# Slot tables of an expert layer: two first tiles instead of one for expert 1, and the tables computed a slot per partition

**Profile.** How to read it: one execution, slowest core, us unless ns; L and a number is a source line. 1 busy time by engine, 2 the same in 40 slices (tenths; PEclk the granted TensorE clock), 3 DMA queues, 4 the chain that set the end, 5 groups by cost and what they waited for, 6 DMA issues and landing times.

```text
span 1027.3 us, 19801 instructions
## 1 busy us (share of the span) xinstructions
PE 983.7 (96%) x5424; PEld 845.0 (82%) x5425; DVE 553.9 (54%) x1324; ACT 442.3 (43%) x1088; POOL 480.1 (47%) x560
## 2 busy tenths in 40 slices
PE   7999899999999999999999969999999999999994
PEld 6889799798998998989988758887878888887773
DVE  5667422425234234242246867766777777767672
ACT  6898633334333342342244333343434434434441
POOL 4666477756777788778635311212121121122121
PEclk9999899999999999999999989999999999999997
DMA  8999477959999999999425923978495959668111
GB/s 184 212 220 220 101 227 254 296 188 327 309 310 336 308 307 323 312 298 296 131 82 175 295 81 107 274 248 265 140 270 142 288 166 263 191 219 252 52 55 49
DMA packets 257486, 225.23 MB, mean 219 GB/s; under 512 B 84620, under 2 KB 189068, under 8 KB 257424
## 3 DMA queue, kind: packets, MB, share of 16 engines
q1 hardware_dynamic: 219344, 185.02, 60.9%
q0 software_dynamic: 9280, 28.62, 8.1%
q10 hardware_dynamic: 28800, 10.83, 4.7%
HBM read 140.68 MB, written 85.82 MB: 220 GB/s over the span
## 4 chain that ended last, share of the span: by engine, by line
PE 69%; DMA 7%; DVE 6%; issue 6%; ACT 5%; ACTq 3%; DVEq 1%; SPq 1%; POOL 1%; POOLq 0%
PE bank L1467 20%; PE bank L1484 19%; PE bank L1569 11%; PE bank L1561 10%; DMA part<-out,yrow 4%; ACT hq L903 3%; PE bank L1399 2%; DMA out<-y_sb,yrow 2%; ACTq L886 2%; DMA q_raw<-q 2%; PE bank L1421 1%; ACT he L912 1%; PE bank L1383 1%; PE bank L1509 1%; PE bank L1407 1%
## 5 line engine op out<-in xcount | busy, mean ns | idle before, releaser
L1569 PE MATMUL bank<-W,he 128*128 (+1 forms) x960 | 229.0, 394 | 8.1 <-DVE he L1204 7.7
L1561 PE MATMUL bank<-W,xe 128*128 (+1 forms) x960 | 227.9, 393 | 8.8 <-DVE xe L1174 8.8
L1569 PEld LDWEIGHTS bank<-W,he 128*128 128x128 f32 x960 | 179.0, 188 | 52.7 <-issue 13.3
L1561 PEld LDWEIGHTS bank<-W,xe 128*128 128x128 f32 x960 | 182.0, 190 | 48.0 <-issue 9.2
L1484 PE MATMUL bank<-W,gs 128*128 128x512 f32 x864 | 217.2, 395 | 0.0
L1467 PE MATMUL bank<-xs,W 128*128 128x384 f32 x832 | 203.9, 343 | 3.4 <-DVE xs L1081 1.7
L1484 PEld LDWEIGHTS bank<-W,gs 128*128 128x128 f32 x864 | 160.6, 188 | 30.9 <-DVE gs L1086 0.7
L744 POOL DMA_INDIRECT out<-y_sb,yrow x40 | 40.7, 1018 | 288.1 <-DVE y_sb L1212 281.3
L903 ACT ACTIVATE hq<-bank 32x256 f32<-32x256 f32 x320 | 119.8, 374 | 108.4 <-issue 99.3
L1467 PEld LDWEIGHTS bank<-xs,W 128*128 128x128 f32 x832 | 151.4, 191 | 11.1 <-issue 3.1
L644 POOL TENSOR_TENSOR raw<-raw,xT 128x512 fp32r<-128x512 f32 x112 | 145.2, 1296 | 9.0
(11 more groups left out here) (176 smaller groups left out, 1001.7 us busy)
## 6 DMA issues: line engine op xcount, KB each, us to landing
W<-split_weights SPq DMA_DIRECT2D x112, 512.0 KB
raw<-moe_w SPq DMA_DIRECT2D x128, 256.0 KB
split_weights<-xT SPq DMA_DIRECT2D x112, 256.0 KB, 4.0
split_weights<-raw SPq DMA_DIRECT2D x112, 256.0 KB
xg<-x_by_expert ACTq DMA_DIRECT2D x160, 64.0 KB
v_pairs<-v SPq DMA_DIRECT2D x16, 544.0 KB, 4.2
q_raw<-q SPq DMA_DIRECT2D x16, 288.0 KB, 3.7
out<-zeros SPq DMA_DIRECT2D x12, 384.0 KB
```

Source lines behind the costliest of these rows:

```text
L1561: ins = nc.tensor.matmul(h2_ps[par][:, f * 512:(f + 1) * 512], xe[par][:, xl, d * P:(d + 1) * P], weights(e, wl, d * FE + f * 512), start= ...
L1569: ins = nc.tensor.matmul(ye_ps[par][:], he[par][:, hl, c * P:(c + 1) * P], weights(e, wl, W1COLS + c * DM), start=(c == 0 and wl + hl == 0 ...
```

**Old kernel.**

| | us |
|---|---|
| median of 3 runs | 1027.08 |
| the runs | 1026.12, 1027.08, 1031.17 |
| the profiled execution, its own time | 1028.99 |
| its span in the profile | 1027.3 |
| PE busy | 983.7 (96% of the span) |
| DVE, ACT, POOL busy | 553.9, 442.3, 480.1 |

**Computes.**

```python
def _moe2_ref(x, w_gate, w_noise, noise, w1, w2):       # x (2304, 512), E = 8, F = 1024
    logits = x @ w_gate
    noise_scale = np.log1p(np.exp(x @ w_noise))
    noisy_logits = logits + noise_scale * noise
    top2 = np.argpartition(-noisy_logits, 2, axis=1)[:, :2]
    top2_l = np.take_along_axis(noisy_logits, top2, axis=1)
    top2_l = top2_l - top2_l.max(-1, keepdims=True)
    top2_w = np.exp(top2_l)
    top2_w /= top2_w.sum(-1, keepdims=True) + 1e-09
    for e in range(E):
        for k in range(2):
            mask = top2[:, k] == e
            h = np.maximum(x[mask] @ w1[e], 0.0)
            out[mask] += top2_w[mask, k, None] * (h @ w2[e])
```

**Modification.**

- EARLY becomes 5, and the new constant EARLY0 = 3 stands where EARLY - 1 stood: tiles 3 and 4 are both of expert 1, made by `set_early` from the rows of groups 0 to 4. Tiles 5 and 6 are then of expert 0, tiles 7 to 9 of expert 1, and from tile 10 on all is as before; there are still 40 tiles, and TABLE is 50.
- The tables: `count_tiles` keeps the first 13 instructions of `set_tables`. `set_columns` computes four values for each slot with the slot on the partition (1 to 32 elements a partition). On PE `spread_columns` multiplies each column, broadcast over 128 stationary columns, by the identity, which puts the 50 values in a row on every partition of bank 0. `set_tables` copies and compares them in four instructions.
- The order: `weigh` of the last group, and with it the group's scatter, comes later on DVE; tile 4 no longer waits for `routed` on any engine; the spread stands within down 2 on PE, after 2 of its 8 chunks; ACT loads tile 4 before `routed` and tile 5 after it; POOL gathers for tiles 3 and 4 before the scatter of tile 3; in the gather of tile 3 it waits for the scatters of tiles 0 to 2.
- The 50-entry constants that POOL made in the last MLP group become single columns.

```diff
-EARLY = 4
+EARLY = 5
+EARLY0 = 3
...
             def set_slot_consts():
...
-                nc.gpsimd.iota(count_to[:], [[1, TABLE]], base=0, channel_multiplier=0, allow_small_or_imprecise_dtypes=True).then_inc(slot_consts, 1)
-                nc.gpsimd.iota(slot_row[:], [[P, TABLE]], base=-EARLY * P, channel_multiplier=0, allow_small_or_imprecise_dtypes=True).then_inc(slot_consts, 1)
+                nc.gpsimd.iota(slot_row[:], [[0, 1]], base=-EARLY * P, channel_multiplier=P, allow_small_or_imprecise_dtypes=True).then_inc(slot_consts, 1)
...
-                if isinstance(j, int) and j == EARLY - 1:
+                if isinstance(j, int) and j == EARLY0:
                     for i in range(2):
-                        pool.wait_ge(y_scattered[i], (EARLY - 1 + 1 - i) // 2 * 16)
+                        pool.wait_ge(y_scattered[i], (EARLY0 + 1 - i) // 2 * 16)
...
             scatter_y(1, 1)
             scatter_y(2, 0)
             gather_part(3, 1)
+            gather_part(4, 0)
             scatter_y(3, 1)
+            scatter_y(4, 0)
             pool.wait_ge(routed, 1)
-            slot_tile(4, 0)
...
             load_x(3, 1)
             move_h(1, 1)
             high_of_h(1, 1)
+            act.wait_ge(meta_taken, 3)
+            load_x(4, 0)
             high_of_x(3, 1)
             move_h(2, 0)
             high_of_h(2, 0)
-
+            high_of_x(4, 0)
+            move_h(3, 1)
             act.wait_ge(routed, 1)
             act.wait_ge(x2_scattered, NG * KT * 16)
-            act.wait_ge(meta_taken, 3)
-            load_x(4, 0)
-            slot_tile(3, 1)
+            act.wait_ge(meta_taken, 4)
+            load_x(5, 1)
+            high_of_h(3, 1)
             slot_tile(4, 0)
...
                     dve.wait_ge(slotted, NG - 1)
-                    then(nc.vector.tensor_copy(early_end[:, some], base[:, 0:2]))
+                    nc.vector.tensor_copy(early_end[:, EARLY0 - 1:EARLY0 + 1], base[:, 0:2])
+                    nc.vector.tensor_copy(early_end[:, EARLY0 + 1:EARLY], base[:, 1:2])
+                    then(nc.vector.tensor_scalar(early_first[:, EARLY0 + 1:EARLY], regions[:, 1:2], float(P), base[:, 1:2], ALU.add, ALU.min))
...
-            def set_tables():
+            def count_tiles():
...
-                then(nc.vector.tensor_tensor(passed[:], end_e[:, None, :].to_broadcast([P, TABLE, E]),
-                                             count_to[:, :, None].to_broadcast([P, TABLE, E]), ALU.is_le))
...
+            def set_columns():
+
+                then(nc.vector.tensor_scalar(passed[:], end_e, lane[:], None, ALU.is_le))
+                then(nc.vector.tensor_tensor(stepped[:], passed[:, None, :].to_broadcast([P, 4, E]), steps[:], ALU.mult))
+                then(nc.vector.reduce_sum(sums[:], stepped[:], AX.X))
...
+                nc.vector.tensor_tensor(columns[:, 3:4], first_row[:], columns[:, 1:2], ALU.subtract).then_inc(columns_set, 1)
+
+            def set_tables():
+
+                dve.wait_ge(columns_spread, 1)
+                nc.vector.tensor_copy(tables[:].rearrange("p k j -> p (k j)"), spread_ps[:, 0:3 * TABLE])
+                then(nc.vector.tensor_scalar(valid[:], spread_ps[:, 3 * TABLE:4 * TABLE], lane[:], None, ALU.is_le))
                 nc.vector.tensor_scalar_mul(keep[:], valid[:], -1.0)
                 nc.vector.tensor_scalar(far[:], valid[:], -float(FAR), float(FAR), ALU.mult, ALU.add).then_inc(routed, 1)
...
             place(NG - 1)
+            split_tile_x(2, 0)
+            turn_h_banks(1, 1)
             weigh(NG - 1)
-            split_tile_x(2, 0)
-            turn_h(1, 1)
+            turn_h_moved(1)
+            count_tiles()
             low_of_h(1, 1)
             finish(0, 0)
             split_tile_x(3, 1)
             turn_h(2, 0)
+            turn_tile_x(4, 0)
+            take_meta(4, 0)
             low_of_h(2, 0)
+            low_of_x(4, 0)
+            set_columns()
+            finish(1, 1)
             set_tables()
-            finish(1, 1)
+            turn_h(3, 1)
+            low_of_h(3, 1)
+            finish(2, 0)
...
+            def spread_columns():
+
+                pe.wait_ge(columns_set, 2)
+                for k in range(4):
+                    ins = nc.tensor.matmul(spread_ps[:, k * TABLE:(k + 1) * TABLE], columns[:, k:k + 1].to_broadcast([P, P]), ident[:, 0:TABLE],
+                                           start=True, stop=True)
+                ins.then_inc(columns_spread, 1)
...
+                if isinstance(j, int) and j == 2:
+                    down_part(j, par, e, range(2))
+                    spread_columns()
+                    down_part(j, par, e, range(2, HC))
...
             expert_up(3, 1)
             expert_down(2, 0)
+            slot_tile(4, 0, False)
             pe.wait_ge(routed, 1)
-            slot_tile(4, 0, False)
```

More of the change, by code:

```diff
@@ L222, in build @@
         hq = sbc("hq", [P, FE // 2])
-        expert_of = sbc("expert_of", [P, TABLE], I32)
-        row_of = sbc("row_of", [P, TABLE], I32)
+        tables = sbc("tables", [P, 3, TABLE], I32)
+        expert_of, row_of, settled = tables[:, 0], tables[:, 1], tables[:, 2]
         ends = sbc("ends", [P, E], I32)
@@ L227, in build @@
         far = sbc("far", [P, TABLE], I32)
-        passed = sbc("passed", [P, TABLE, E])
-        stepped = sbc("stepped", [P, TABLE, E])
-        past = sbc("past", [P, TABLE])
-        row_f = sbc("row_f", [P, TABLE])
-        first_row = sbc("first_row", [P, TABLE])
-        first_slot = sbc("first_slot", [P, TABLE])
-        settled = sbc("settled", [P, TABLE], I32)
-        end_row = sbc("end_row", [P, TABLE])
-        valid = sbc("valid", [P, TABLE])
+        valid = sbc("valid", [P, TABLE])
+        passed = sbc("passed", [P, E])
+        stepped = sbc("stepped", [P, 4, E])
+        sums = sbc("sums", [P, 4])
+        columns = sbc("columns", [P, 4])
+        first_row = sbc("first_row", [P, 1])
+        end_row = sbc("end_row", [P, 1])
+        settled_i = sbc("settled_i", [P, 1], I32)
         skip_to(57408)
@@ L1230, in set_early @@
                 if second:
-                    nc.vector.scalar_tensor_tensor(out=regions[:, 0:2], in0=early_first[:, some], scalar=float(P), in1=early_end[:, some], op0=ALU.add, op1=ALU.min)
+                    newest = slice(EARLY0 - 1, EARLY, EARLY - EARLY0)
+                    nc.vector.scalar_tensor_tensor(out=regions[:, 0:2], in0=early_first[:, newest], scalar=float(P), in1=early_end[:, newest], op0=ALU.add, op1=ALU.min)
                 nc.vector.tensor_scalar_mul(early_keep[:, some], early_valid[:, some], -1.0)
@@ L1292, in set_tables @@
-                then(nc.vector.reduce_sum(first_slot[:], stepped[:], AX.X))
-                then(nc.vector.scalar_tensor_tensor(out=settled[:], in0=first_slot[:], scalar=float(EARLY), in1=odd[:, 0:TABLE], op0=ALU.add, op1=ALU.add))
-                then(nc.vector.tensor_single_scalar(settled[:], settled[:], 1, ALU.arith_shift_right))
-                nc.vector.tensor_scalar(settled[:], settled[:], 16.0, 16.0, ALU.mult, ALU.max)
-                then(nc.vector.tensor_tensor(stepped[:], passed[:], row_step[:, None, :].to_broadcast([P, TABLE, E]), ALU.mult))
@@ L1297, in set_tables @@
-                then(nc.vector.reduce_sum(past[:], stepped[:], AX.X))
-                nc.vector.scalar_tensor_tensor(out=first_row[:], in0=past[:], scalar=regions[:, 0:1], in1=slot_row[:], op0=ALU.add, op1=ALU.add)
-                then(nc.vector.tensor_tensor(stepped[:], passed[:], end_step[:, None, :].to_broadcast([P, TABLE, E]), ALU.mult))
-                then(nc.vector.reduce_sum(end_row[:], stepped[:], AX.X))
-                then(nc.vector.tensor_scalar(end_row[:], end_row[:], base[:, 0:1], -float(P), ALU.add, ALU.add))
@@ L1564, in up_half, with down_part @@
                     ins.then_inc(up_done, 1)
-            def down_half(j, par, e, half):
-                for c in range(half * HC // 2, (half + 1) * HC // 2):
+            def down_part(j, par, e, chunks):
+                for c in chunks:
                     for wl, hl in ((0, 0), (1, 0), (0, 1)):
@@ L1570, in down_half @@
                                                start=(c == 0 and wl + hl == 0), stop=(c == HC - 1 and hl == 1))
-                if half:
+                if c == HC - 1:
                     ins.then_inc(down_done, 1)
@@ L1586, in expert_down @@
                 pe.wait_ge(he_low, j + 1)
-                for half in range(2):
-                    down_half(j, par, e, half)
+                if isinstance(j, int) and j == 2:
+                    down_part(j, par, e, range(2))
+                    spread_columns()
+                    down_part(j, par, e, range(2, HC))
+                else:
+                    down_part(j, par, e, range(HC))
             def slot_tile(j, par, first):
```

49 lines of the change are left out of this document (29 added, 20 removed).

**Forecast.** PE, busy 96% of the span, was taken as the bound, so only its waits could be won: 0.3 + 11.6 - 0.5 + 1.3 = 12.7, taken as 12.6, and 1027.1 - 12.6 = 1014.5 us; range 1011.5 to 1018.5.

**After the run.** Change in run time: -1.2%.

| us | before | after |
|---|---|---|
| median of 5 runs each, taken together | 1028.77 | 1016.02 |
| lowest to highest | 1026.12 to 1031.17 | 1011.93 to 1019.43 |
| the profiled execution, its own time | 1028.99 | 1015.75 |
| its span, granted clock | 1027.3, 0.986 | 1014.1, 0.994 |

The ratio is 0.988, its 95% interval 0.984 to 0.992: faster by 12.7 us, with an interval of some 4 us to either side. Forecast were 1014.5 us and a gain of 12.6.

A forecast was written before the change was run, and what follows sets the result against it.

The forecast's parts named there:

- Part 1: At down 1: the last group's weighing moves behind tile 1's transposes, counting moves ahead of its low half; PE gains 0.3 us.
- Part 2: The wait before up 4: tile 4 is loaded before `routed`, PE does not idle, its clock does not fall; gain 11.6.
- The 2.8 us for the clock: At up 4, before: 8.28 us to down 3's start against 5.45 for up 3, put down to granted clock 0.50.
- margin at down 3: Down 3, due near 596.9, needs tile 3's low half, which DVE ends at 595.0; margin given as 1.7 us.
- 1 us perhaps: At the spread in down 2: if DVE's columns are late, PE pays one for one, 1 us perhaps; margin 0.7.
- Part 3: The spread in down 2: four new fp32 matmuls of 50 columns on PE cost 0.5 us, bounds 0.45 and 1.8.
- Part 4: Expert 2's weights: the load takes 40.0 us, so down 10 waits about 1.6 us for `w2_ready`.
- window of 38.4: From down 6's end to down 10 PE has seven halves, 38.4 us, for expert 2's load; before, nine halves, 49.4.
- Part 5: Down 3 to down 12: the stretch takes 100.4 us in place of 101.7, a gain of 1.3.
- Rival (a): DVE falls behind at tiles 3 and 4, and again at tile 7; price 2 to 4 us, 1016.5 to 1018.5; chance 0.12.
- From tile 12 on nothing differs: Behind down 12: no gain or loss expected, 0 us for down 12 to 39.

The follow-up runs named there:

- dummy products: To the kernel before, 36 matmuls into an unread bank behind down 2, keeping PE busy in the wait before up 4; 1027.93 us, ratio 0.9997.
- load ahead: To the changed kernel, ACT's load of tile j + 2 issued ahead of `high_of_x` of tile j + 1; 1015.13 us, ratio 0.9877.
- w1 early: To the changed kernel with ACT's load ahead of `high_of_x`, SP loads w1 once up products, not down products, are through; 1009.75 us, ratio 0.9801.
- tables alone: The changed kernel's tables and later weights, but EARLY = 4, so tile 4 still waits for `routed`; 1026.83 us, ratio 0.9978 of the kernel before.
- fifth tile alone: The changed kernel with EARLY = 5 but the old tables behind tile 2, no spread; 1020.98 us, ratio 0.9909 of the kernel before.
- load behind `high_of_h`: To the kernel before, ACT's load of tile j + 2 issued behind `high_of_h` of tile j; 1076.43 us, ratio 1.045.

**Why the prediction was right.**

The number was, within 1.5 us, and so was the mechanism that carries it. The 1.5 comes from the kernel before, from whose median of three, 1027.1, the gain was taken; the median of five is 1028.77. So the time stands at the upper edge of the 1013 to 1016 that the prediction gave to its own forecast. The gains, 12.6 and 12.7, agree better than the measurement can tell (4 us to either side), and the terms do not agree as well as their sum. Step by step:

- **Part 1** (0.3): 0.35. Down 1 waited 0.79, forecast 0.8. Moving the weights back made it 1.96, as the same working says.
- **Part 2** (11.6): the wait before up 4 is gone, and up 4 is at full clock. The step that failed is the split within it. The 2.8 us for the clock could not be had alone (0.5 us were, in the run with dummy products): DVE, held up by the same tables, let down 3 begin only 0.5 us sooner. The sum of both was right because the change takes away the tables too.
- In Part 2 the load of tile 4 was taken to land beside scatters that it was not reckoned against. With the scatters ahead of it, in the run with the weights at their old place, x was there by 579.98. DVE turned x at 582.16, not 581.4, and the columns were set at 586.5, not 586.1. (The margin at down 3 is 1.9 by the prediction's own times, 596.9 less 595.0, not 1.7; DVE was through at 595.3 and down 3 began at 597.13 without a wait.) The bound of "1 us perhaps" for PE held: its wait was 0.44 by the row and 0.7 by the run with the spread a chunk later.
- **Part 3** (0.5, bounds 0.45 to 1.8): the term of the sum that was too small. The spread costs 0.8 on PE, and the wait for columns 0.7 more, which had been given a margin of 0.7 and no price. The records show 8 matmuls for the 4 of 50 columns, and 0.81 / 8 = 0.10 us for one is near the 0.12 of the row of 16 columns; the price was right and was counted over half their number. Down 2 to 3 thus took 12.5, where 11.5 was forecast.
- **Part 4** (load 40.0, wait 1.6): the load took 39.5 (635.78 to about 675.3), which leaves 1.1 over the window of 38.4, and PE came to down 10 some 0.6 us late through waits for DVE at down 9 and the halves before it. A wait of 0.5 was left. The loads of three other executions took 40.2, 41.5 and 40.2 (weights moved back, load ahead, w1 early). In the first two PE was on time: the wait was 1.8 us in the one, and 3.1, 5.0 with the clock, in the other. The rule by which the load was reckoned holds; the window of 38.4 us is real, and in the changed kernel DVE's lateness hid half of what was over it. The Trainium skill (DMA: Bandwidth & Descriptors, Measured) gives 341 GB/s for a transfer of 1 MB, issued from GpSimd. By it no wait would have come; here SP's transfers of 512 KB, two in flight, brought 8.4 MB in 39.5 to 41.5 us, 202 to 212 GB/s, and the prediction went by the trace.
- **Part 5** (1.3): 0.9. The waits and longer halves between down 3 and down 12 come to 1.9 us, where 1.6 at down 10 alone was forecast: 0.6 up to down 9, 0.7 up to down 10 and 0.6 up to down 12. That these come so near to one wait of 1.6 is luck. The wait at down 12 is 0.31, next to nothing, as forecast, and DVE waited for expert 2's first gather only 1.24 us, not 2.47. Finish 9 to 10 took 12.24 (674.18 to 686.42), not the 13.44 carried over. Rival (a) was there in part, at tile 7 and not at tile 3 (finish 3 at 606.07, forecast near 605.9):

```profile
652.27 0.75 DVE L1220 SCALAR_TENSOR_TENSOR y_sb<-bank,slot_w,part 128x512 f32<-128x512 f32 x1 [2.11 <-DMA part<-out,yrow]
```

- "From tile 12 on nothing differs" gave no room for what happened there: 1.4 us were gained, in executions whose waits at the first tiles of an expert differ from one kernel to the next (0 to 2.5 us at down 17). The runs with slack in the rounds show why such waits stay: with 2.4 us of ACT's issues out of the way, PE waits nowhere between down 3 and down 38; without that, DVE's and ACT's round is as long as PE's, and nothing is caught up. That gain of 1.4 was luck, as its size goes. That DVE keeps PE's pace was assumed nearly everywhere (Part 5 counts its chain, at PE's 10.98 a tile), and it was the property of the kernel that the prediction should have looked at first.

**What to carry to other kernels.**

Where a second engine's round is as long as the busy engine's, as here, a saving at one place can be handed back in part at the next gather, and small terms can't simply be summed. First give the round slack, by moving DMA issues into a wait that the issuing engine has anyway, and then count. A transfer that was covered by lateness elsewhere shows itself once that lateness is cured; so look at its window against PE's own pace, not against the pace of the profile. And a stall and the slow clock behind it are one term if another engine is held up by the same cause.

**What the runs showed of the hardware.**

Waits of about 2 us were enough for PE's lower clock, and their length did not decide alone. The waits, and the granted clock of a window of 4 us at or behind them:

| wait before | us | granted clock |
|---|---|---|
| up 4, kernel before | 8.78 | 0.50 |
| up 4, tables alone | 4.21 | 0.63 |
| down 3, fifth tile alone | 3.62 | 0.64 |
| down 10, load ahead | 3.12 | 0.70 |
| up 10, load behind `high_of_h`, kernel before | 2.77 | 1.00 |
| down 27, fifth tile alone | 2.46 | 0.70 |
| down 17, dummy products | 2.45 | 0.61 |
| down 17, fifth tile alone | 2.26 | 0.69 |
| down 12, kernel before | 2.05 | 1.00 |
| down 3, dummy products | 1.99 | 1.00 |
| down 1, weights moved back | 1.96 | 0.60 |
| down 39, w1 early | 1.83 | 0.71 |
| down 39, kernel before | 1.73 | 1.00 |

```profile
676.39 5.70 PE L1561 MATMUL bank<-W,xe 128*128 x24 [2.77 <-DVE xe L1174]
```

```profile
990.30 7.40 PE L1596 MATMUL bank<-W,he 128*128 x24 [1.83 <-DVE he L1214]
```

The first row is up 10 of the kernel before with ACT's load behind `high_of_h`, the second down 39 of the last kernel; the same product took 5.86 us in the kernel before. A wait of 1.83 lowered the clock and ones of 1.99, 2.05 and 2.77 did not; what else decides was not tried. Where it fell behind waits of 1.96 to 3.62, the half behind the wait took 7.2 us to the next start, 1.7 more than its 5.5; so a wait of about 2 us may cost 2 or 3.7.

The last of ACT's load DMAs, 8 KB, had landed 4.0 us after its issue ended beside a load of expert weights (707.49 to 711.5; the DMA share from 708 to 712 is 1.04) and 1.3 us after without one (721.24 to 722.57; DMA share 0.02 from 716 to 720 and 0.37 from 720 to 724).
